# Gate weights split from the lead-in on, the carried row's product first, loads and stores behind a pass's products

**Profile.** The page is one execution under the profiler, slowest core; times in us unless marked ns, Lnnn a source line. Parts: engine busy times, 40 slices in busy tenths (PEclk is TensorE's granted clock), DMA queues, the critical chain, the costliest instruction groups (busy, mean ns, idle before and its releaser), DMA issues. The chain is left out here.

```text
span 1208.2 us, 45398 instructions
## 1 busy us (share of the span) xinstructions
PE 1124.7 (93%) x19443; PEld 976.5 (81%) x19443; DVE 804.7 (67%) x1615; ACT 625.7 (52%) x1388; POOL 349.8 (29%) x338
## 2 busy tenths in 40 slices
PE   1767899999999999999999999999998999999996
PEld 0446779788796979888797979788877999999996
DVE  5795968787775878787787777636276455545553
ACT  4857375564746465574647375543434334433442
POOL 7140433340605133331506042300002222232222
PEclk9988999999999999999999999999998999999999
DMA  8222421030302121030303020000305633344411
GB/s 170 63 71 43 106 48 36 4 80 3 81 4 56 28 44 40 19 65 3 81 4 76 9 48 10 16 15 4 119 9 186 210 114 107 126 144 137 141 40 32
DMA packets 157138, 78.30 MB, mean 65 GB/s; under 512 B 131029, under 2 KB 144866, under 8 KB 156960
## 3 DMA queue, kind: packets, MB, share of 16 engines
q1 hardware_dynamic: 148560, 59.04, 19.3%
q0 software_dynamic: 4384, 11.88, 3.6%
q10 hardware_dynamic: 4016, 4.73, 1.2%
HBM read 66.15 MB, written 10.67 MB: 64 GB/s over the span
## 5 line engine op out<-in xcount | busy, mean ns | idle before, releaser
L1184 PE MATMUL pO<-wo_sb,hid 128*128 128x384 f32 x576 | 208.8, 502 | 0.2 <-ACT x L975 0.2
L970 ACT ACTIVATE silu<-pGV 128x256 f32<-128x256 f32 x144 | 55.1, 383 | 206.6 <-PE pGV L1170 205.9
L1184 PEld LDWEIGHTS pO<-wo_sb,hid 128*128 128x128 f32 x576 | 104.0, 193 | 57.2 <-issue 2.9
L1168 PE MATMUL pGV<-xT_hi,wg_hi 128*128 128x256 f32 x432 | 134.2, 311 | 1.2 <-issue 1.2
L1518 ACT ACTIVATE h_hi<-pH 128x240 fp32r<-128x240 f32 x128 | 47.5, 371 | 158.8 <-PE pH L1463 158.8
L751 DVE TENSOR_TENSOR hid<-silu,pGV 128x256 f32<-128x256 f32 x144 | 59.3, 414 | 101.2 <-ACT silu L970 100.8
L526 POOL TENSOR_TENSOR qcs<-qin,kin 128x384 f32<-128x384 f32 x24 | 24.9, 1036 | 351.4 <-issue 329.5
L1169 PE MATMUL pGV<-xT_lo,wg_hi 128*128 128x256 f32 x432 | 121.9, 282 | 1.6 <-issue 1.6
L1170 PE MATMUL pGV<-xT_hi,wg_lo 128*128 128x256 f32 x432 | 121.8, 282 | 0.0
L1169 PE MATMUL pGV<-xT_lo,wv_hi 128*128 128x256 f32 x432 | 121.5, 281 | 0.0
L1168 PE MATMUL pGV<-xT_hi,wv_hi 128*128 128x256 f32 x432 | 121.5, 281 | 0.0
(11 more groups left out here) (306 smaller groups left out, 3123.9 us busy)
## 6 DMA issues: line engine op xcount, KB each, us to landing
raw<-in_moe_w SPq DMA_DIRECT2D x20, 768.0 KB, 8.3
w_sb<-in_moe_w SPq DMA_DIRECT2D x16, 768.0 KB, 7.7
re<-in_a_re SPq DMA_DIRECT2D x24, 192.0 KB, 3.1
im<-in_a_im SPq DMA_DIRECT2D x24, 192.0 KB, 3.6
qin<-in_q SPq DMA_DIRECT2D x24, 192.0 KB, 3.0
kin<-in_k SPq DMA_DIRECT2D x24, 192.0 KB, 3.9
vin<-in_v SPq DMA_DIRECT2D x24, 192.0 KB, 4.0
routed_rows<-x ACTq DMA_DIRECT2D x24, 192.0 KB, 2.4
```

Of the source, the lines that this page charges most:

```text
L970: s.activation(act_g[f % 2], pGV[f % 2][:, 0:TOKS], ACT.Silu).then_inc(sm["act_ready"], 1)
L1168: mm.matmul(to, hi, x_hi[:, kk, :], start=(kk == 0), stop=False)
L1184: ins = mm.matmul(pO[:, 0:HD], hid[:, f, s_ * P:(s_ + 1) * P], wo_sb[:, f, :], start=(f == 0), stop=(f == NF - 1))
```

**Timings so far.**

| what | us |
|---|---|
| time, median of 3 | 1212.21 (1205.08 to 1213.28) |
| profiled execution, time | 1210.51 |
| profiled execution, span of the profile | 1208.2 |
| TensorE (PE) busy | 1124.7 (93%) |
| VectorE (DVE) busy | 804.7 (67%) |
| ScalarE (ACT) busy | 625.7 (52%) |
| GpSimd (POOL) busy | 349.8 (29%) |

**Task.**

```python
# attention: B, H, S, D = 4, 8, 768, 48
mag = sqrt(a_re * a_re + a_im * a_im)
scale = minimum(mag, 0.999) / (mag + 1e-06)
a_re_n, a_im_n = (a_re * scale, a_im * scale)
for t in range(S):
    new_re = ar * S_re - ai * S_im          # ar, ai: a_re_n, a_im_n of step t
    new_im = ar * S_im + ai * S_re
    kv = einsum('bhd,bhe->bhde', k[:, :, t], v[:, :, t])
    S_re, S_im = (new_re + kv, new_im)
    y[:, :, t] = einsum('bhd,bhde->bhe', q[:, :, t], S_re)

# gated layer: 3072 rows, d_model 384, d_ff 1536
rms = sqrt(mean(x * x, axis=-1, keepdims=True) + 1e-06)
xn = x / rms * rms_g
g = xn @ w_gate
out = (g * (1 / (1 + exp(-g))) * (xn @ w_val)) @ w_out

# experts: E, F = 8, 1024; the row's best of the logits of its normalised row
h = maximum(x[mask] @ w1[e], 0)
out[mask] = gate_w[mask, None] * (h @ w2[e])
```

**Patch.** Four of the 18 pieces of the weights are split in the lead-in, fourteen in pass 0 and none in pass 1, all of them in the two PSUM tiles `pGV`. The lead-in's list of steps is put in another order; in it the product `dd` is made by VectorE instead of GpSimd, the clearing of `A` comes last, the squares of the expert embeddings go from VectorE to ScalarE, and ScalarE runs one square root on a constant before the data is waited for. In the phase step the product with the carried row comes ahead of the product over the unit's own steps, for unit 0 and, in the lead-in, for unit 1. The loads of queries, keys and values of a pass from 2 on wait until the products of the pass before are done, and the store of the first chunk's rows is issued by SP at that point instead of by ScalarE. The transfer of the fifth third (`third(4)`) is issued before the decays of pass 2.

```diff
-PIECES_AHEAD = 14
+SPLITS = 2 * 3 * KC
...
-FIRST_STEPS = [("pre", step, u) for step, u in (
-    ("roots", 0), ("roots", 1), ("masks", 0), ("signs", 0), ("sums", 0), ("signs", 1), ("sums", 1), ("recip", 0), ("recip", 1), ("clear", 0),
-    ("quotients", 0), ("quotients", 1), ("tangent", 0), ("double", 0), ("angle", 0), ("phase", 0), ("tangent", 1), ("double", 1), ("angle", 1),
-    ("own", 0), ("phase", 1), ("sines", 0), ("rotate", 0), ("own", 1), ("clear", 1), ("sines", 1), ("rotate", 1))]
+FIRST_STEPS = [
+    ("pre", "roots", 0), ("pre", "roots", 1), ("pre", "masks", 0), ("pre", "signs", 0), ("pre", "sums", 0), ("pre", "recip", 0), ("pre", "quotients", 0),
+    ("pre", "signs", 1), ("pre", "sums", 1), ("pre", "tangent", 0), ("pre", "double", 0), ("wts", "high", 0), ("wts", "high", 1), ("wts", "split", 0),
+    ("pre", "angle", 0), ("pre", "recip", 1), ("pre", "phase", 0), ("wts", "low", 0), ("wts", "split", 1), ("wts", "low", 1), ("wts", "high", 2),
+    ("pre", "own", 0), ("pre", "quotients", 1), ("pre", "tangent", 1), ("pre", "sines", 0), ("pre", "double", 1), ("wts", "split", 2), ("wts", "high", 3), ("wts", "low", 2),
+    ("pre", "angle", 1), ("pre", "own", 1), ("pre", "phase", 1), ("wts", "split", 3), ("pre", "rotate", 0), ("pre", "sines", 1), ("wts", "low", 3),
+    ("pre", "rotate", 1), ("pre", "clear", 0), ("pre", "clear", 1)]
 ZERO_STEPS = [
     ("lev", "turn", 0), ("lev", "turn", 1), ("lev", "turn", 2), ("lev", "turn", 3), ("lev", "turn", 4), ("lev", "turn", 5), ("lev", "first", 0),
...
-    ("wts", "high", 0), ("lev", "turn", 6), ("lev", "turn", 7), ("next", "squares", 0), ("wts", "high", 1), ("lev", "turn", 8), ("lev", "turn", 9),
-    ("wts", "split", 0), ("lev", "turn", 10), ("lev", "turn", 11), ("next", "signs", 0), ("lev", "first", 1), ("wts", "split", 1), ("wts", "low", 0),
...
-    ("lev", "blocks", 0), ("lev", "level", 5), ("pre", "phase", 0), ("pre", "angle", 1), ("wts", "split", 12), ("wts", "split", 13), ("wts", "low", 12), ("wts", "low", 13),
+    ("wts", "high", 4), ("lev", "turn", 6), ("lev", "turn", 7), ("next", "squares", 0), ("wts", "high", 5), ("lev", "turn", 8), ("lev", "turn", 9),
+    ("wts", "split", 4), ("lev", "turn", 10), ("lev", "turn", 11), ("next", "signs", 0), ("lev", "first", 1), ("wts", "split", 5), ("wts", "low", 4),
...
+    ("lev", "blocks", 0), ("lev", "level", 5), ("pre", "phase", 0), ("pre", "angle", 1), ("wts", "split", 16), ("wts", "split", 17), ("wts", "low", 16), ("wts", "low", 17),
...
-    ("lev", "level", 0), ("next", "signs", 1), ("pre", "roots", 0), ("pre", "roots", 1), ("wts", "high", 14), ("glu", "gate", 0), ("glu", "silu", 0), ("glu", "hid", 0), ("glu", "gate", 1), ("glu", "silu", 1), ("glu", "hid", 1), ("wts", "split", 14), ("wts", "low", 14), ("wts", "high", 15), ("pre", "sums", 0),
-    ("lev", "level", 1), ("pre", "sums", 1), ("wts", "split", 15), ("wts", "low", 15), ("wts", "high", 16), ("glu", "gate", 2), ("glu", "silu", 2), ("glu", "hid", 2), ("wts", "split", 16), ("wts", "low", 16), ("wts", "high", 17), ("pre", "recip", 0),
-    ("lev", "level", 2), ("pre", "quotients", 0), ("wts", "split", 17), ("glu", "gate", 3), ("glu", "silu", 3), ("glu", "hid", 3), ("wts", "low", 17), ("glu", "gate", 4), ("glu", "silu", 4), ("glu", "hid", 4), ("pre", "recip", 1), ("pre", "quotients", 1),
+    ("lev", "level", 0), ("next", "signs", 1), ("pre", "roots", 0), ("pre", "roots", 1), ("glu", "gate", 0), ("glu", "silu", 0), ("glu", "hid", 0), ("glu", "gate", 1), ("glu", "silu", 1), ("glu", "hid", 1), ("pre", "sums", 0),
+    ("lev", "level", 1), ("pre", "sums", 1), ("glu", "gate", 2), ("glu", "silu", 2), ("glu", "hid", 2), ("pre", "recip", 0),
+    ("lev", "level", 2), ("pre", "quotients", 0), ("glu", "gate", 3), ("glu", "silu", 3), ("glu", "hid", 3), ("glu", "gate", 4), ("glu", "silu", 4), ("glu", "hid", 4), ("pre", "recip", 1), ("pre", "quotients", 1),
...
-                body(-1, ("pre",))
+                body(-1, ("pre", "wts"))
...
+                    def store(m):
+
+                        sp.wait_ge(sm["x2_ready"], m * U + 1 + ONE)
+                        sp.dma_start(xd[m * U * P:(m * U + 1) * P, 0:HD], x2[0][:, :]).then_inc(x2_stored[0], 16)
...
                     third(3)
+                    third(4)
                     decays(2)
-                    third(4)
...
+
+                        sp.wait_ge(sm["y_ready"], i * U + U)
+                        sp.wait_ge(sm["kv_ready"], going_on(i * U + U - 2) + CREDIT)
+                        store(i - 2)
                         if i < NP - 1:
                             queries_and_keys(i + 1)
                         values(i)
+                    store(NP - 2)
...
-                    for t, val in ((ident, 0.0), (upto, 1.0), (last, 0.0), (halfpi, float(np.float32(np.pi / 2)))):
+                    for t, val in ((halfpi, float(np.float32(np.pi / 2))), (ident, 0.0), (upto, 1.0), (last, 0.0)):
...
-                                g.tensor_tensor(dd[u][:, :, :], a1[u][:, :, :], den[u][:, :, :], ALU.mult).then_inc(sm["dd_ready"], 1)
+                                if i >= 0:
+                                    g.tensor_tensor(dd[u][:, :, :], a1[u][:, :, :], den[u][:, :, :], ALU.mult).then_inc(sm["dd_ready"], 1)
...
-                    link(w.tensor_tensor(embs[:, :], emb_sb[:, :], emb_sb[:, :], ALU.mult))
-                    link(w.tensor_reduce(embn[:, 0:1], embs[:, :], AX.X, ALU.add))
...
                                     dve.wait_ge(sm["den_ready"], np_ + u + 1)
+                                    if i < 0:
+                                        dve.wait_ge(sm["a1_ready"], np_ + u + 1)
+                                        w.tensor_tensor(dd[u][:, :, :], a1[u][:, :, :], den[u][:, :, :], ALU.mult).then_inc(sm["dd_ready"], 1)
                                     w.scalar_tensor_tensor(out=rm[u][:, :, :], in0=mag[u][:, :, :], scalar=0.999, in1=mag[u][:, :, :],
...
+                    act.wait_ge(consts, 1)
+                    s.activation(rms[:, 0:1], halfpi[:, :], ACT.Sqrt).then_inc(sm["root_resident"], 1)
+                    act.wait_ge(sm["root_resident"], 1)
...
                             elif step == "masks":
+                                act.wait_ge(sm["small_loaded"], 48)
+                                s.activation(embs[:, :], emb_sb[:, :], ACT.Square, accum_out=embn[:, 0:1]).then_inc(sm["emb_ready"], 2)
                                 act.wait_ge(sm["emb_ready"], 2)
...
-                                act.dma_start(xd[bass.ds(chunk * P, P), 0:HD], x2[s_][:, :]).then_inc(x2_stored[s_], 16)
+                                if x >= OUT_FIRST or i == NP:
+                                    act.dma_start(xd[bass.ds(chunk * P, P), 0:HD], x2[s_][:, :]).then_inc(x2_stored[s_], 16)
...
                             elif step == "phase":
                                 u = x
-                                pe.wait_ge(sm["th_ready"], np_ + u + 1)
+                                carried = not opens(np_ + u)
+                                row_first = carried and (u == 0 or i < 0)
                                 if u == 0:
 
...
                                 else:
+                                    pe.wait_ge(sm["nr_ready"], np_ + u)
                                     pe.wait_ge(sm["thr_ready"], np_ + u + ONE)
                                     before_it = thr[u - 1]
-                                ins = mm.matmul(pM[:, 0:HD], upto[:, :], th[u][:, :, :].rearrange("p h d -> p (h d)"), start=True, stop=opens(np_ + u))
-                                if opens(np_ + u):
-                                    ins.then_inc(sm["thp_ready"], 1)
-                                    continue
-                                mm.matmul(pM[:, 0:HD], last[:, :], before_it[:, :, :].rearrange("p h d -> p (h d)"),
-                                          start=False, stop=True).then_inc(sm["thp_ready"], 1)
+                                row = before_it[:, :, :].rearrange("p h d -> p (h d)")
+                                if row_first:
+                                    mm.matmul(pM[:, 0:HD], last[:, :], row, start=True, stop=False)
+                                pe.wait_ge(sm["th_ready"], np_ + u + 1)
+                                ins = mm.matmul(pM[:, 0:HD], upto[:, :], th[u][:, :, :].rearrange("p h d -> p (h d)"),
+                                                start=not row_first, stop=row_first or not carried)
+                                if carried and not row_first:
+                                    ins = mm.matmul(pM[:, 0:HD], last[:, :], row, start=False, stop=True)
+                                ins.then_inc(sm["thp_ready"], 1)
                             elif step == "level":
```

(34 more changed lines are left out.)

**Forecast.** The prediction took TensorE to bound the steady passes (busy 481.24 of 490 us) and to be idle ahead of them. Its terms, 6 - 1 + 7 = 12 us off 1212.2, gave 1200 us, range 1192 to 1208.

**Effect.** Change in run time: -0.71%.

| | before | after |
|---|---|---|
| time, median of 7 | 1208.59 (1203.85 to 1213.28) | 1199.81 (1198.61 to 1205.96) |
| ratio, 95% interval | | 0.9929 (0.9905 to 0.9952) |
| span of the profiled execution | 1208.2 | 1197.3 |

What follows compares the result with a forecast made beforehand.

Steps and rivals of the forecast that it cites:

- The larger chance, 0.50: Whole kernel: faster by over 1% at 0.50, within 1% at 0.45, slower by over 1% at 0.05.
- Lead-in and pass 0, 5 us in all: Before pass 1: pass 0 starts 6 us earlier; a wait on the weights' transfer in it may cost 1 us.
- Pass 1, 7 us: Pass 1 loses its four weight splits, about 8.9 us; as TensorE is not full there, 7 us are counted.
- The price of 8.9 us: Four splits in pass 1: 4.9 us for scaled weights and 3.0 us for three of four subtractions, about 8.9 us in all.
- Steady passes, nothing: Steady passes: holding loads and moving half of the row stores leaves TensorE's work the same, so nothing is counted.
- The other side: ScalarE waits on late weight pieces, lead-in and pass 0 lose their gain, later loads stop TensorE 1 us in eleven passes: 1216 us.

**Why the prediction was right in its sum and wrong in its terms.**

**The cause.** The kernel became 0.7% faster (ratio 0.9929, 0.9905 to 0.9952) through two parts of the change: the lead-in's part (the new order of its steps, the product on VectorE, the early square root, the squares on ScalarE), and the loads of queries, keys and values held until the products of the pass before are done. With both, and the weights split where they were before, the ratio is 0.9930 (0.9899 to 0.9960), the whole of the gain. Moving four pieces of the weights out of pass 1 gave nothing that shows. Each part alone gives 0.20 to 0.25%: the loads alone 0.9975 (0.9953 to 0.9996), the lead-in alone 0.9980 (0.9953 to 1.0007). These add up to 0.9955, somewhat less than the whole; the intervals allow it. With the loads and the store moved, adding the lead-in's part and the place of the fifth third took the time on one chip from 1204.49 (1200.69 to 1208.04) to 1198.05 us (1197.36 to 1200.95), so the lead-in's part is clear of noise there; whether the two help each other is open. The new order of the products in the phase step came with the lead-in's part, and neither it nor the place of the fifth third was tried by itself.

**Point by point.** The prediction gave 1200 us (1192 to 1208) as the sum of 6 us from the lead-in, 1 us lost in pass 0, 7 us from pass 1, and nothing from the steady passes. That was 12 us off the 1212.2 us of three executions; over seven the kernel before takes 1208.59, and the gain is 8.6 us. The time came out at 1199.81 us, but the terms did not, and that the number was met is luck twice over: in the terms, and in the time that they were taken from. The larger chance, 0.50, stood on a gain of over 1%.

- *Lead-in and pass 0, 5 us in all.* Right in direction and near in size. The first reciprocal ran 5.5 us earlier, the early square root took two table loads of 1.28 us each out of the chain (the prediction counted one), and the last rotation ended 5.6 us earlier, where 6 were forecast. The start of pass 1 moved ahead by only 3.7 us, so pass 0, counted from that rotation, lost 1.9 us and not 1. The other traces set the size: with four pieces in the lead-in pass 1 starts at 96.9, 97.8 or 98.8 us, without them at 96.1 or 96.8, and with the old lead-in at 98.8, 100.3 or 100.5. So by their means the new lead-in is worth 3.4 us by then, and the pieces take 1.3 of that back.
- *Pass 1, 7 us.* This step failed: "Since TensorE is not full there, I count 7 us". An engine that is not full is not the one to relieve: here that was VectorE. Pass 1 took 78.4 us after the change and 78.2 before, and 76.8 with the four pieces put back there; single traces of this pass scatter by 4 us, but the stretch in which the pieces stood does not. Between the same two instructions of VectorE it took 22.8 to 23.0 us in all five kernels with the pieces, and VectorE was busy for all but 0.1 us of it; without them it took 23.7. There 5.9 us of work added to VectorE made it 4.7 us longer, and 6.4 us added to TensorE, where the pieces had taken 5.6, made it 0.4 us shorter. The price of 8.9 us was too high as well, since the busy times of two groups that overlap had been added.
- *The clock in pass 1.* Relieved of the pieces, TensorE had a granted clock of 0.90 in pass 1 in both executions that were profiled without them, and 0.94 with unused products in their place; in the five profiled with the pieces it was 0.98, 0.97, 0.97, 0.94 and 0.91, so scatter is part of this. TensorE's busy time in the pass stayed at 69 us although it had less to do. In the stretch just named the clock was 0.78 and 0.81 without the pieces, 0.93 with the unused products in their place and 0.93 to 1.00 with the pieces. The Trainium skill says in "TensorE: Matmul & The Clock Gate", section "What's actually happening", that the throttled clock is the default and activity lifts it. These clocks, 0.78 and 0.81 with the idle time and 0.93 with it filled, agree.
- *Steady passes, nothing.* The prediction said that a later issue of the loads changes "what is issued when, not what TensorE has to do". That is true, and still the wrong question: this term was put at nothing with no look at what runs beside the loads. Passes 4, 7 and 10, the middle ones of the later three batches, took 212.1 and 211.0 us together in the two executions profiled with the loads in their old place, and 206.5 to 207.1 us in the six with the loads moved. Before, TensorE was idle for 7.0 of these 212 us, after the change for 4.8; the other 3.4 us are busy time, in two of the three passes a spell at half the clock right behind a stand, in which eight products took 4.54 us instead of 2.85. Such a spell followed in four of the six middle passes with the loads in their old place and in one of eighteen with the loads moved. That the loads' place does this is shown by the kernel that changed nothing else. How it does is not shown by a run, but the traces point to the transfers of instructions, of 16 KB each: all 29 stands of 0.6 us and more in passes 2 to 10 of the eight traces, 23 of them in the middle passes, ended 1.2 to 1.7 us after the end of such a transfer. In the last 2 us ahead of the stand of pass 4 the DMA engines were busy for all of the time before the change and for 3% after it, and in passes 4 and 7 the transfer started only 0.1 to 0.4 us ahead of the stand with the loads in their old place, 0.8 to 1.7 with the loads moved. Instructions that come late because the loads are in the way would fit all of this; nothing was run to try it.
- *The other side.* The prediction feared that later loads would stop TensorE for 1 us in each of eleven passes. No pass from 2 on is longer after the change.

So 7 us that were not there and 7 us that were not seen (7.4 between the traces in the passes from 2 on, 2 to 3 us by the medians with that part alone) took each other's place in the sum.

**What to carry to other kernels.**

Before work is taken off an engine in some stretch, look which engine has no gap there, and add work to each in turn if the rows don't tell: what lengthens the stretch is what bounds it. Measure such a stretch between two instructions that all the kernels have, as whole passes can scatter by more than the part in question. Where another engine bounds it, idle time of TensorE can be used for free, and filling it kept the clock up here, so it is a good place for odd work and not a place to clear. Where TensorE is full, look at what starts to move data while it runs a burst of many small products: the place of a load can matter even if nobody waits for it.

**What the runs showed of the hardware.**

- The length of a stand of TensorE does not settle whether the clock falls behind it. Of the stands in passes 4, 7 and 10, those of 1.79, 1.77 and 1.81 us at the last state product were followed by a spell at half the clock, in which eight products took 4.54 us instead of 2.85; another of 1.79 us at the same place was not. Of those at the output products just ahead of it, one of 2.29 us was not, and one of 2.32 us and one of 1.63 us were (3.27 and 3.81 us for the eight products).
- Every stand of TensorE of 0.6 us or more in passes 2 to 10 (29 in eight traces) ended 1.2 to 1.7 us after the end of a transfer of 16 KB of instructions.
- Kernels with the same work in a pass can have a granted clock of 0.98 in one execution and 0.91 in another, and be 3 us longer there. A single pair of traces is thus no measure of a part of 2 us; the sum of three passes over eight traces was, and so was a stretch that one busy engine bounds (22.81 to 22.95 us in five kernels, at granted clocks from 0.93 to 1.00).
- VectorE and GpSimd slow each other: in the lead-in before, an addition of 1e-6 to 384 columns on VectorE took 0.36 us with GpSimd idle and 1.15 us while GpSimd multiplied, and a product of 384 columns on GpSimd took 1.31 us beside that addition and 0.99 beside a reciprocal. The Trainium skill states in "Advanced Engine Details and Errata", section "Mode Summary", that the two share VectorE's second port to SBUF; the rows agree.
